# Storing x with features on rows, and turning the inverse totals instead of the attention output

## The edit

`x_dram` becomes (features, tokens). A pair's output is no longer turned: VectorE copies the inverse totals of all 5 tiles, 10 numbers on each partition, along 64 columns each (`widen`, in the fourth step of the next pair), TensorE turns that wide copy tile by tile in the places where it turned the output, and VectorE multiplies `o_sb` by it. The turns of x in the dense stage (`turn_x`, `turn_first_x`) go; ScalarE and VectorE split x from the loaded buffer instead of from PSUM. The store of a pair is one DMA instead of two, the load of a chunk one instead of three. Waits change accordingly. Cut to its core:

```diff
-        x4 = x_dram[0:TOK, :].rearrange("(b s) (c e) -> b c s e", b=NB, e=2 * D)
+        x4 = x_dram.rearrange("(c e) (b s) -> b c e s", b=NB, e=2 * D)
...
-                    dst = x4[p % NB, p // NB]
-                    sp.dma_start(dst[0:MAIN, :].rearrange("(t p) d -> p t d", p=P), x_sb[p % 2][:, 0:QT - 1, :]).then_inc(x_out[p % 2], 16)
-                    sp.dma_start(dst[MAIN:S, :], x_sb[p % 2][0:LAST, QT - 1, :]).then_inc(x_out[p % 2], 16)
+                    sp.dma_start(x4[p % NB, p // NB], x_sb[p % 2]).then_inc(x_out[p % 2], 16)
...
-            def turn_out(p, tile, bank, at):
+            def turn_inverse(p, tile, bank, at):
+
                 if tile == 0:
-                    pe.wait_ge(o_read, p + 1)
-                if tile == QT - 1:
-                    pe.wait_ge(rem_read, p + 1)
+                    pe.wait_ge(widened, p + 1)
                 m = rows(tile)
-                nc.tensor.transpose(bank[0:m, at:at + P], o_sb[:, tile * P:tile * P + m], id_sb[:, :]).then_inc(turn_done, 1)
+                nc.tensor.transpose(bank[:, at:at + m], inv_wide[p % 2][0:m, tile, :], id_sb[0:m, 0:m]).then_inc(turn_done, 1)
...
-            dense.turn_first_x(pe)
             misc_free(PAIRS_A, 0)
...
+            def widen(p):
+
+                dve.wait_ge(norm_step, 2 * p + 2)
+                if p >= 2:
+                    dve.wait_ge(turn_done, QT * (p - 1))
+                one = inv[p % 2][:, :, :]
+                many = bass.AP(one.tensor, one.offset, [one.ap[0], [1, 2 * QT], [0, D]])
+                nc.vector.tensor_copy(inv_wide[p % 2][:, :, :].rearrange("p t (c d) -> p (t c) d", d=D), many).then_inc(widened, 1)
...
-                nc.vector.tensor_tensor(x_sb[p % 2][0:m, tile:tile + tiles, :].rearrange("p t (c d) -> p t c d", c=2),
-                                        bank[0:m, at:at + tiles * P].rearrange("p (t c d) -> p t c d", c=2, d=D),
-                                        by, ALU.mult).then_inc(x_done, tiles)
+                dve.wait_ge(o_read, p + 1)
+                if tile + tiles == QT:
+                    dve.wait_ge(rem_read, p + 1)
+                nc.vector.tensor_tensor(x_sb[p % 2][:, cols], o_sb[:, cols], bank[:, at:at + m], ALU.mult).then_inc(x_done, tiles)
...
+                if t == 3 and real(g - 1):
+                    widen(g - 1)
...
         def load_x(sp, c):
-            for j in range(CH):
-                sp.dma_start(x_nat[:, j, :], x_tiles[c, :, j, :]).then_inc(x_in[j], 16)
+            sp.dma_start(x_t, x_dram[:, c * CN:(c + 1) * CN].rearrange("(k p) t -> p k t", p=P)).then_inc(x_in, 16)
...
-            def turn_x(c, j):
-                n = c * CH + j
-                pe.wait_ge(x_in[j], 16 * (c + 1))
-                if n:
-                    pe.wait_ge(xt_ready, n)
-                if j == 0 and c >= 3:
-                    pe.wait_ge(x2_copied, CH * (c - 2))
-                for k in range(KT):
-                    last = nc.tensor.transpose(turn[:, k, :], x_nat[:, j, k * P:(k + 1) * P], id_sb[:, :])
-                last.then_inc(turned, 1)
```

More of the change, by code:

```diff
@@ L92 @@
     load_first_weights: object
-    turn_first_x: object
-    split_first_x_high: object
-    split_first_x_low: object
+    split_x_high: object
+    split_x_low: object
     split_first_high: object
@@ L119 @@
     x2_copied: object
-    turned: object
+    xt_ready: object
     scattered: object
@@ L188, in bias_and_attention @@
         bias.append(buf("bias1", [P, QT, 2, S]))
-        x_sb = [buf(f"x_sb{i}", [P, QT, 2 * D]) for i in range(2)]
+        x_sb = [buf(f"x_sb{i}", [P, QT * 2 * D])[:, 0:S] for i in range(2)]
         o_sb = buf("o_sb", [P, S])
@@ L209, in bias_and_attention @@
         inv = [buf(f"inv{i}", [P, QT, 2]) for i in range(2)]
+        inv_wide = [buf(f"inv_wide{i}", [P, QT, 2 * D]) for i in range(2)]
         score, pt_a, pt_b, misc, o_acc = mem.score, mem.pt_a, mem.pt_b, mem.misc, mem.o_acc
@@ L234, in bias_and_attention @@
         turn_done = sem("turn_done")
-        norm_step = sem("norm_step")
+        norm_step, widened = sem("norm_step"), sem("widened")
         padded = sem("padded")
@@ L299, in over @@
             for i in range(2):
-                engine.wait_ge(x_out[i], 32 * PAIRS_A // 2)
+                engine.wait_ge(x_out[i], 16 * PAIRS_A // 2)
         def banks_read(engine):
@@ L368, in sync @@
                 if g == LASTP:
-                    sp.wait_ge(x_out[LAST_OF_FIRST % 2], 32 * (LAST_OF_FIRST // 2 + 1))
+                    sp.wait_ge(x_out[LAST_OF_FIRST % 2], 16 * (LAST_OF_FIRST // 2 + 1))
                     dense.load_x(sp, 0)
@@ L381, in sync @@
             dense.load_third_weights(sp)
-            sp.wait_ge(x_out[(LAST_OF_FIRST + 1) % 2], 32 * ((LAST_OF_FIRST + 1) // 2 + 1))
+            sp.wait_ge(x_out[(LAST_OF_FIRST + 1) % 2], 16 * ((LAST_OF_FIRST + 1) // 2 + 1))
             dense.load_second_x(sp)
@@ L385, in sync @@
             sp.wait_ge(x_done, QT * PAIRS_A)
-            dst = x4[p % NB, p // NB]
-            sp.dma_start(dst[0:MAIN, :].rearrange("(t p) d -> p t d", p=P), x_sb[p % 2][:, 0:QT - 1, :]).then_inc(x_out[p % 2], 16)
-            sp.dma_start(dst[MAIN:S, :], x_sb[p % 2][0:LAST, QT - 1, :]).then_inc(x_out[p % 2], 16)
+            sp.dma_start(x4[p % NB, p // NB], x_sb[p % 2]).then_inc(x_out[p % 2], 16)
             for i in range(2):
-                sp.wait_ge(x_out[i], 32 * PAIRS_A // 2)
+                sp.wait_ge(x_out[i], 16 * PAIRS_A // 2)
         def tensor(pe, dense):
@@ L515, in tensor @@
                 if turn_of(g, t):
-                    turn_out(*turn_of(g, t), misc, TURN_AT)
+                    turn_inverse(*turn_of(g, t), misc, TURN_AT)
                 if t == QT - 1 and real(g - 1):
@@ L521, in tensor @@
                 pe.wait_ge(neg_done[c], QT * PAIRS_A)
-            dense.turn_first_x(pe)
             misc_free(PAIRS_A, 0)
             for tile in range(1, QT - 1):
-                turn_out(LASTP - 1, tile, misc, tile * P)
+                turn_inverse(LASTP - 1, tile, misc, tile * P)
             pe.wait_ge(pta_read, QT * PAIRS_A)
-            turn_out(LASTP - 1, QT - 1, pt_a, 0)
+            turn_inverse(LASTP - 1, QT - 1, pt_a, 0)
             for slot in range(1, MID + 1):
@@ L533, in tensor @@
             for tile in range(QT - 1):
-                turn_out(LASTP, tile, misc, tile * P)
-            turn_out(LASTP, QT - 1, pt_a, 0)
+                turn_inverse(LASTP, tile, misc, tile * P)
+            turn_inverse(LASTP, QT - 1, pt_a, 0)
         def scalar(act, dense):
@@ L627, in scalar @@
             for j in range(CH):
-                dense.split_first_x_high(act, j)
+                dense.split_x_high(act, 0, j)
             dense.split_second_high(act)
@@ L673, in inverse @@
                 nc.vector.reciprocal(inv[p % 2][:, :, :], guarded[:, :, :]).then_inc(norm_step, 1)
+            def widen(p):
[5 more added lines that the diff above has]
+                nc.vector.tensor_copy(inv_wide[p % 2][:, :, :].rearrange("p t (c d) -> p (t c) d", d=D), many).then_inc(widened, 1)
             def scaled(p, tile, tiles, bank, at):
-                m = rows(tile)
+                m = (tiles - 1) * P + rows(tile + tiles - 1)
+                cols = slice(tile * P, tile * P + m)
                 if tile <= 1 and p >= 2:
-                    dve.wait_ge(x_out[p % 2], 32 * (p // 2))
-                dve.wait_ge(norm_step, 2 * p + 2)
+                    dve.wait_ge(x_out[p % 2], 16 * (p // 2))
                 dve.wait_ge(turn_done, QT * p + tile + tiles)
-                by = inv[p % 2][0:m, tile:tile + tiles, :]
-                by = bass.AP(by.tensor, by.offset, [by.ap[0], [2, tiles], [1, 2], [0, D]])
-                nc.vector.tensor_tensor(x_sb[p % 2][0:m, tile:tile + tiles, :].rearrange("p t (c d) -> p t c d", c=2),
-                                        bank[0:m, at:at + tiles * P].rearrange("p (t c d) -> p t c d", c=2, d=D),
-                                        by, ALU.mult).then_inc(x_done, tiles)
+                dve.wait_ge(o_read, p + 1)
+                if tile + tiles == QT:
+                    dve.wait_ge(rem_read, p + 1)
+                nc.vector.tensor_tensor(x_sb[p % 2][:, cols], o_sb[:, cols], bank[:, at:at + m], ALU.mult).then_inc(x_done, tiles)
             def copy_main(p):
                 if p:
-                    dve.wait_ge(turn_done, QT * p - 1)
+                    dve.wait_ge(x_done, QT * p - 1)
                 dve.wait_ge(o_done, p + 1)
@@ L694, in copy_rest @@
                 if p:
-                    dve.wait_ge(turn_done, QT * p)
+                    dve.wait_ge(x_done, QT * p)
                 dve.wait_ge(rem_done, p + 1)
@@ L750, in vector @@
             inverse(LASTP)
+            widen(LASTP)
             for j in range(CH):
-                dense.split_first_x_low(dve, j)
+                dense.split_x_low(dve, 0, j)
             dense.split_second_low(dve)
@@ L846, in dense_and_routing @@
         route = mem.pt_a
```

(52 more changed lines are left out.)

## The computation

```python
attn = np.exp(scores)                                     # 4 batches, 8 heads, 576 x 576
attn = attn / (np.sum(attn, axis=-1, keepdims=True) + 1e-09)
out = np.matmul(attn, v)                                  # head size 64
x = out.transpose(0, 2, 1, 3).reshape(2304, 512)          # tokens x features
h = x @ w_in                                              # 512 -> 2048
g = h - np.tanh(h)
x2 = g @ w_out                                            # 2048 -> 512
# then the routed experts, from x2
```

## Where the time went without the edit

| what | value |
|---|---|
| median of 3 runs | 1062.93 us (1061.31 to 1063.47) |
| the profiled execution's own time | 1065.04 us |
| its span in the profile | 1063.3 us |
| TensorE busy in the span | 1022.9 us (96%) |
| VectorE busy | 683.4 us (64%) |
| ScalarE busy | 632.4 us (59%) |
| granted TensorE clock, mean | 0.996 of full speed |

### One profiled run, no edit

One profiled execution on the slowest core, in us unless ns is written; L12 is line 12 of the kernel. 1 busy time (PEld: TensorE's weight loads), 2 busy tenths in 40 slices (PEclk: granted clock), 3 DMA queues, 4 the chain that ended last, 5 costly groups with the idle time before them and its releaser, 6 DMA issues. The chain is left out here.

```text
span 1063.3 us, 19139 instructions
## 1 busy us (share of the span) xinstructions
PE 1022.9 (96%) x6612; PEld 796.6 (75%) x6612; DVE 683.4 (64%) x1554; ACT 632.4 (59%) x1340; POOL 89.9 (8%) x134
## 2 busy tenths in 40 slices
PE   6889999999999999999999999999998999999995
PEld 2256666666665899988988989888877888878884
DVE  7987777777787796766657657768754452732321
ACT  6987777777787685666556556667732442722421
POOL 0000000000000000000100100101023232331221
PEclk9999999999999999999999999999999999999999
DMA  7771343431503530000000100201115351621111
GB/s 225 266 245 53 82 154 89 147 90 47 169 24 104 169 109 1 30 31 30 30 2 30 31 1 30 81 30 41 56 51 193 130 193 39 225 85 44 35 44 31
DMA packets 68945, 92.17 MB, mean 87 GB/s; under 512 B 24935, under 2 KB 36583, under 8 KB 68839
## 3 DMA queue, kind: packets, MB, share of 16 engines
q1 hardware_dynamic: 63654, 79.32, 23.2%
q0 software_dynamic: 4192, 11.07, 3.2%
q10 hardware_dynamic: 1008, 0.61, 0.2%
HBM read 66.19 MB, written 25.73 MB: 86 GB/s over the span
## 5 line engine op out<-in xcount | busy, mean ns | idle before, releaser
L1012 PE MATMUL score<-dl_xt,dl_weights 128*128 128x384 f32 x1152 | 220.9, 340 | 0.0
L1012 PEld LDWEIGHTS score<-dl_xt,dl_weights 128*128 128x128 f32 x1152 | 201.5, 188 | 7.8 <-issue 3.0
L580 ACT ACTIVATE at_prob<-at_neg,at_negmax 128x576 f32<-128x576 f32 (+1 forms) x160 | 123.7, 773 | 49.0 <-DVE at_negmax L663 39.9
L1192 ACT ACTIVATE dl_val<-score 128x384 f32<-128x384 f32 x96 | 47.2, 492 | 137.7 <-PE score L1012 133.5
L1289 DVE SCALAR_TENSOR_TENSOR dl_sq<-dl_sq,dl_val 128x384 f32<-128x384 f32 x96 | 53.5, 558 | 104.9 <-ACT dl_sq L1194 103.3
L663 DVE CUSTOM_DVE_ANT_0 at_neg<-score,at_bias 128x576 f32<-128x576 f32 (+1 forms) x160 | 113.9, 748 | 2.1 <-PE score L423 1.7
L1842 PE MATMUL o_acc<-dl_weights,ex_ht_hi 128*128 128x512 f32 x336 | 109.0, 405 | 1.5 <-issue 1.5
L1812 PE MATMUL score<-dl_weights,ex_xt_hi 128*128 128x512 f32 x336 | 105.6, 395 | 0.0
L438 PE MATMUL o_acc<-at_prob_t,at_v_nat 128*64 128x512 f32 (+1 forms) x320 | 85.7, 616 | 1.2 <-DVE at_o_sb L691 1.2
L1507 POOL DMA_INDIRECT slot_dram<-slot_rows,slot_i x18 | 17.8, 989 | 737.3 <-DVE slot_i L1370 733.7
L431 PEld LDWEIGHTS pt_b<-id_sb,at_prob 128*128 128x128 f32 (+1 forms) x320 | 32.0, 140 | 63.5 <-ACT at_prob L580 48.1
(11 more groups left out here) (227 smaller groups left out, 2003.5 us busy)
## 6 DMA issues: line engine op xcount, KB each, us to landing
dl_raw<-in_moe_w SPq DMA_DIRECT2D x12, 1024.0 KB
ex_raw_b<-in_moe_w SPq DMA_DIRECT2D x8, 1024.0 KB
at_bias<-bias_dram SPq DMA_DIRECT2D x3, 2304.0 KB, 10.4
bias_dram<-at_prob SPq DMA_DIRECT2D x20, 288.0 KB, 2.1
at_k_all<-in_k SPq DMA_DIRECT2D x16, 288.0 KB, 3.5
at_q_all<-in_q SPq DMA_DIRECT2D x16, 288.0 KB, 4.5
at_v_nat<-in_v SPq DMA_DIRECT2D x16, 288.0 KB, 3.1
bias_dram<-at_rows_sb SPq DMA_DIRECT2D x16, 288.0 KB, 3.6
```

Of the source, the lines that this page charges most:

```text
L580: nc.scalar.activation(prob[n % 2][0:m, c, :], neg[c][n % 2][0:m, :], ACT.Exp, bias=negmax[c][n % 2][0:m, 0:1], scale=-1.0, accum_out=tota ...
L1012: last = nc.tensor.matmul(h_ps[m % NHB][:, 0:CN], w[f // KT][:, k, fc], x[c % 2][:, k, :], start=k == 0 and n == 0, stop=k == KT - 1 and n ...
```

## Timing with the edit

About level: a run takes 0.23% less time than it did.

The changed kernel takes 1059.97 us (median of 17 runs, 1058.76 to 1061.74), the kernel before 1063.07 us (median of 17, 1061.19 to 1063.85). The ratio is 0.9977, 95% interval 0.9971 to 0.9984: faster by 0.23%, 2.4 us by the ratio and 3.1 us by the medians. The two figures differ mainly because the runs of the kernel before lie in two groups, 6 from 1061.2 to 1061.9 us and 11 from 1062.9 to 1063.9 us, and the median is one of the second group.

What follows compares the result with a forecast made beforehand. The prediction took TensorE to bound the kernel before and after the change. Its terms, -9.0 - 0.5 + 1.5 = -8.0 us, took 1062.9 to 1054.9 us, with a range of 1051.0 to 1059.5 us.

Steps and rivals of the forecast that it cites:

- TensorE bounds the dense stage, so turns taken away shorten it.: Dense stage: TensorE is busy for all of a 100 us stretch, so work taken from it comes off the time.
- Sixty turns are worth their busy time, 9.0 us, 0.15 us each.: Dense stage: removing 60 turns of x from TensorE saves their busy time, -9.0 us.
- The turns of the inverse totals cost what the turns of the output did.: Attention: turning inverse totals instead of the output costs TensorE the same, so both cancel.
- VectorE's copy takes 0.8 us and lets 0.1 us show in each pair, 1.5 us in all.: Attention, fourth step: the 640-column copy delays biased scores beyond 0.7 us of slack, +1.5 us over 16 pairs.
- The 12 turns at the end of the attention give 0.5 of their 1.5 us.: End of attention: removing 12 turns of x saves only 0.5 us, as TensorE would otherwise wait for VectorE there.
- The larger packets lie on no path.: Loading of x: its larger and fewer packets lie on no path; no term in the sum.

## Afterwards

### Why the prediction was right in direction and wrong in size

Forecast was a gain of 8.0 us, measured are 3.1 us by the medians (1063.07 to 1059.97). The main cause of the measured gain is the work that left TensorE in the dense stage: 60 turns, 6.4 us in the profile; with the same number of turns put back the stage grew by 6.6 us and the kernel took 1066.98 us. The largest part of what is missing is that this term had been put at 9.0 us. The attention lost 2.0 us to a thing that the forecast had said would cancel, in place of 1.5 us that it had put down to another; and 1.5 us of the missing gain show in no stretch of the two traces where the change acts.

- *TensorE bounds the dense stage, so turns taken away shorten it.* Right: from 395 to 770 us TensorE waits for nothing, before and after, and each of the four middle chunks became 1.33 us shorter.
- *Sixty turns are worth their busy time, 9.0 us, 0.15 us each.* This term was mis-sized, by 2.6 us. Four turns are busy for 0.60 us, but the next matmul starts after 0.44 us; a group's busy time includes the tail of its last matmul, under which the next group starts. The start-to-start time is the price, and it stood in the trace before the change. The Trainium skill, Perfetto Trace Analysis, section "Identifying the Most-Contended Engine", says that matmul busy time is not a good measure of how close TensorE is to its roofline, because matmuls are pipelined. The 0.60 and 0.44 us here show that overlap, and that it also spoils busy time as a price.
- *The turns of the inverse totals cost what the turns of the output did.* This step failed, in one of five tiles. The last tile was turned as 128 rows by 64 columns and is now turned as 64 rows by 64 columns, amid matmuls of 128 rows. That cost 0.16 us in each pair (17.51 to 17.67 us), 2.0 us over the attention. With the same tile turned from all 128 rows, four times the elements, the pair was back at 17.51 us and the kernel took 1055.82 us. With the 64-row turn done twice in a row a pair grew by 0.06 us only, so it is the change of rows that costs, and not each 64-row turn. The Trainium skill, TensorEngine Tiling (Array Packing), section "Key Properties", says that changing the tiling mode drains TensorE. For 128 to 64 rows the trace agrees, in that the turn and its weight load start later, 0.16 us for the way there and back. The change to 64 columns with all rows kept, which the page lists as a mode as well, showed no such cost before (0.49 and 0.11 us start to start, as with a full tile); here the measurement decides.
- *VectorE's copy takes 0.8 us and lets 0.1 us show in each pair, 1.5 us in all.* Wrong in both: it takes 0.49 us (640 columns, where the forecast went by copies of 256 and 512 columns) and leaves 0.54 us between the end of the biased scores and TensorE's next use of them, and added alone to the kernel before it left the time where it was (1062.62 against 1062.84 us, ratio 0.9999, 0.9990 to 1.0008). That the attention lost about the number forecast for it, 2.0 against 1.5 us, is luck: it lost it for another reason.
- *The 12 turns at the end of the attention give 0.5 of their 1.5 us.* Right in kind, less in size: from the last exponential to the first product of the dense stage it is 0.2 us less. The 12 turns took 1.2 us from their first start to the next matmul, and TensorE now waits 1.0 us there for VectorE to empty the bank, a time that those turns used to fill:

```profile
PE misc L465 <- DVE at_o_sb L700: 1.0, 1, 1.0
```

- *The larger packets lie on no path.* Nothing in the runs speaks against it; it was not tested by itself.

The terms that the traces show are -6.4 us in the dense stage, -0.2 us just before it and +2.0 us in the attention, -4.6 us together. Of the 4.9 us between the forecast gain of 8.0 us and the measured one of 3.1 us, 2.6 us are the price of the turns in the dense stage, 0.3 us the turns at the end of the attention, and 0.5 us the difference between the loss expected in the attention and the one found. The other 1.5 us are what the traces have more than the medians; against the gain of 2.4 us by the ratio it would be 2.2 us. In the same way the time fell by 4.2 us with all 128 rows turned, where the attention gave back 2.0.

A part of both is probably TensorE's clock. Behind the start of the dense stage, after TensorE has waited 2 us or more for VectorE, the granted clock falls for a part of a stretch of 5 us from the level of 2.4 GHz to that of 1.2, in some profiles and not in others (rows: busy time of each engine, then granted clock, in stretches of 5 us). After:

```profile
355.00:360.00 5.00, 2.79 (x14) 2.18 (x13) 4.71 (x10) 2.57 (x6) 0.00 (x0) 0.97 0.29 78
360.00:365.00 5.00, 5.00 (x20) 4.57 (x19) 4.27 (x6) 4.14 (x7) 0.00 (x0) 0.69 0.62 204
```

With all 128 rows turned:

```profile
355.00:360.00 5.00, 4.30 (x22) 3.95 (x23) 4.69 (x9) 4.57 (x8) 0.00 (x0) 1.00 0.38 59
360.00:365.00 5.00, 4.95 (x25) 4.15 (x24) 4.49 (x6) 3.72 (x9) 0.00 (x0) 1.00 0.69 215
```

The fall takes (0.03 + 0.31) x 5 = 1.7 us of clock. The profiled execution of before had it as well, with 0.66 from 355 to 360 us, so it cancels between these two traces. What it costs shows in the length of the dense stage. The kernel before took 427.1 us there with the fall, and 425.7 us in the profile without it, that of the kernel before with VectorE's copy added. The changed kernel took 420.7 us with the fall, and 419.5 us without it, with all 128 rows turned. That is 1.2 to 1.4 us for one fall, and a gain of 6.2 us from the change where neither side has it.

Over all runs the fall need not cancel. The mean granted clock is 0.9956 in 17 runs of the changed kernel, 0.9963 in 21 of the kernel before, 0.9968 in 5 with all rows turned. Of about 1060 us that is 0.7 us lost by the changed kernel against before, and 1.3 us against the one with all rows. The mean is a rough measure, as it also counts the end of the program, where TensorE has no work left (before, the clock is at 0.50 from 1060 us on). But among the 21 runs of the kernel before, the 9 shortest have a mean clock of 0.9971 and the 12 longest of 0.9957, and their medians are 1061.7 and 1063.2 us: 1.5 us of clock and 1.5 us of time, about one fall. That the missing clock of the runs is this fall is therefore likely and not shown, and why the changed kernel has more of it was not tested; of the 1.5 us, 0.8 us stay without a cause.

### What to carry to other kernels

Price work on TensorE by the time from its start to the next start, not by its group's busy time, whose last matmul runs under its successor; here that is nearly all of the way from 9.0 to 6.4 us (fifteen groups at 0.44 us are 6.6 us). When a rearrangement lets a short tile change from few columns to few rows, look at what stands around it: a padded turn of 128 x 128 was cheaper than one of 64 x 64 amid 128-row matmuls, by 0.16 us each time, and the kernel with the padded turn was 0.65% faster than before instead of 0.23%, though the clock has a part in that difference. The distance between like instructions in two traces shows such effects to a hundredth of a microsecond, where the times scatter by about three.

### What the runs showed of the hardware

- The change of TensorE from 128 to 64 rows and back costs 0.16 us in all around one turn, shown neither as a wait nor as a longer matmul, but as later starts; a change from 128 to 64 columns cost nothing here.
- VectorE copies 640 fp32 columns within SBUF, each of 10 numbers read 64 times over, in 486 ns, where 512 columns from PSUM take 674 ns.
- The granted clock fell behind TensorE's wait at the start of the dense stage in the profiles of before and after (0.66 and 0.69 of full speed in a stretch of 5 us), and did not with all 128 rows turned, whose wait was as long as before (2.5 us in both, and 2.2 us in the changed kernel). With the 64-row turn done twice it fell twice, the first time at the end of the attention (0.73 from 345 to 350 us). One fall cost 1.2 to 1.4 us of the dense stage; what decides whether it comes is open.
